# Mask factors and powers shared with ScalarE, fewer spare products, slot products earlier, and loads held to three in line

## What was changed

ScalarE computes half of the mask factors (four heads) and the inputs of the powers' scan; VectorE computes the other half, scans each half by itself and waits for ScalarE's in between. The spare products of TensorE read a tile of zeros that VectorE sets first, ten ahead of the first scores in place of seven, and none in place of four after them. Loads of q, k, v wait so that at most three are in line. In the second expert tile the slot products and what VectorE makes of them come ahead of the second half of the upward products, and the transposes of the gathered rows one step earlier.

```diff
@@ loads, SyncE
             def load_qk(n):
+                if n >= 3:
+                    sp.wait_ge(kv_in[(n - 3) % (U * B)], 16 * ((n - 3) // (U * B) + 1))
                 sp.dma_start(qk_t[:, n % (U * B)], qk_cols[n]).then_inc(qk_in[n % (U * B)], 16)
             def load_kv(n):
+                if n >= 1:
+                    sp.wait_ge(qk_in[n % (U * B)], 16 * (n // (U * B) + 1))
                 sp.dma_start(kv_n[:, n % (U * B)], kv_rows[n]).then_inc(kv_in[n % (U * B)], 16)
@@ ScalarE
             act.dma_start(qk_t[:, 0], qk_cols[0]).then_inc(qk_in[0], 16)
+            act.wait_ge(ident_ok, 1)
+            nc.scalar.activation(spare[:, :], ident[:, 0:1], ACT.Copy, scale=ident[:, 0:1])
+            act.wait_ge(after_ok, 1)
+            act.wait_ge(lam_in, 16)
+            for h in range(PAIRS):
+                ins = nc.scalar.activation(mask_mul[:, h, :], after[:, :], ACT.Copy, scale=lam_sb[:, h:h + 1])
+            ins.then_inc(mask_half, 1)
+            pair_lam = lam_sb[:, H:H + PAIRS].unsqueeze(2)
+            act.wait_ge(pow_zero, 1)
+            nc.scalar.copy(pow_mul[:, :, 1:C], pair_lam.broadcast_to([P, PAIRS, C - 1]))
+            nc.scalar.copy(pow_one[:, :, 0:1], pair_lam).then_inc(pow_set, 1)
@@ VectorE
+            nc.vector.memset(zeros[:, :], 0.0).then_inc(zeros_ok, 1)
...
-            link(nc.vector.tensor_tensor(mask_mul[:, :, :], after[:, :].unsqueeze(1).broadcast_to([P, H, C]),
-                                         lam_sb[:, 0:H].unsqueeze(2).broadcast_to([P, H, C]), ALU.mult))
-
-            nc.vector.tensor_tensor_scan(flat(dmask), flat(mask_mul), flat(mask_one), 0.0, ALU.mult, ALU.add).then_inc(mask_ok, 1)
+
+            def mask_scan(hs):
+                return nc.vector.tensor_tensor_scan(flat(dmask[:, hs, :]), flat(mask_mul[:, hs, :]), flat(mask_one[:, hs, :]), 0.0,
+                                                    ALU.mult, ALU.add)
+
+            own = slice(PAIRS, H)
+            link(nc.vector.tensor_tensor(mask_mul[:, own, :], after[:, :].unsqueeze(1).broadcast_to([P, H - PAIRS, C]),
+                                         lam_sb[:, own].unsqueeze(2).broadcast_to([P, H - PAIRS, C]), ALU.mult))
+            mask_scan(own)
+            dve.wait_ge(mask_half, 1)
+            mask_scan(slice(0, PAIRS)).then_inc(mask_ok, 1)
 
             def decay_powers():
-                pair_lam = lam_sb[:, H:H + PAIRS].unsqueeze(2)
-                dve.wait_ge(pow_zero, 1)
-                nc.vector.tensor_copy(pow_mul[:, :, 1:C], pair_lam.broadcast_to([P, PAIRS, C - 1]))
-                link(nc.vector.tensor_copy(pow_one[:, :, 0:1], pair_lam))
+                dve.wait_ge(pow_set, 1)
                 nc.vector.tensor_tensor_scan(flat(qpow), flat(pow_mul), flat(pow_one), 0.0, ALU.mult, ALU.add).then_inc(qpow_ok, 1)
...
             result(0, 0, early_scale[:, 0:1])
-            hidden_lo(0, 1)
-            relu_half(1)
             dve.wait_ge(slot_mm, 1)
             link(nc.vector.tensor_reduce(slot_sum[:, :], bank[7][:, 0:2 * NTAB].rearrange("p (c t) -> p t c", c=2), AX.X, ALU.add))
             nc.vector.tensor_scalar(slot_tok[:, :], slot_sum[:, :], float(N), None, ALU.add).then_inc(slots_ok, 1)
+            hidden_lo(0, 1)
+            relu_half(1)
             hidden_lo(1, 1)
@@ TensorE
             def keep_clock(count):
...
-                    nc.tensor.matmul(bank[7][:, 0:P], ident[:, :], ident[:, :], start=True, stop=True)
+                    nc.tensor.matmul(bank[7][:, 0:P], zeros[:, :], zeros[:, :], start=True, stop=True)
...
                         unit_qk(i, sl + 1, first)
-                        if first and sl == 0:
-                            keep_clock(4)
...
-            pe.wait_ge(ident_ok, 1)
-            keep_clock(7)
+            pe.wait_ge(zeros_ok, 1)
+            keep_clock(10)
             unit_qk(0, 0, True)
...
             hidden_T(0, 1)
-            e_upward(wts, 1, range(J // 2, J))
-
-
             pe.wait_ge(pos_ok, 1)
             for n in range(NT):
                 last = nc.tensor.matmul(bank[7][:, 0:2 * NTAB], in_slot[:, n, :], tok_in[:, n].rearrange("p c t -> p (c t)"),
                                         start=(n == 0), stop=(n == NT - 1))
             last.then_inc(slot_mm, 1)
+            e_upward(wts, 1, range(J // 2, J))
             pe.wait_ge(e_y, 1)
             pe.wait_ge(elo, early_count(1, PIECES - 1))
             e_downward(wts, range(1), 1)
             hidden_T(1, 1)
-            e_downward(wts, range(1, 7), 1)
+            e_downward(wts, range(1, 6), 1)
             pe.wait_ge(xs_in[0], 16)
             transposes(XS, xs[:, 0, :], xs_tr)
-            e_downward(wts, range(7, K2), 1)
+            e_downward(wts, range(6, K2), 1)
```

More of the change, by code:

```diff
@@ L143, in build @@
         after = new("after", [P, C])
+        spare = new("spare", [P, 1])
         XB = 2 * J * BW * 4
@@ L172, in build @@
         ident = new("ident", [P, P])
+        zeros = new("zeros", [P, P])
         tri = new("tri", [P, P], BF16)
@@ L253, in build @@
             sem(s) for s in ("ident_ok", "after_ok", "pow_zero", "consts_ok", "mask_ok", "qpow_ok"))
+        mask_half, pow_set, zeros_ok = sem("mask_half"), sem("pow_set"), sem("zeros_ok")
         qdec_ok = sem("qdec_ok")
```

## The program it belongs to

```python
Dmask = np.where(rel >= 0, lam[:, None, None] ** rel[None, :, :], 0.0)
for b in range(nb):
    intra = np.einsum('bhic,bhjc->bhij', qb, kb) * Dmask[None]
    intra = np.einsum('bhij,bhjd->bhid', intra, vb)
    inter = np.einsum('bhid,bhde->bhie', qb * lam_pow[None], kv_state)
    out[:, :, sl] = intra + inter
    kb_dec = kb * rev_pow[None]
    kv_state = lam_block[None, :, None, None] * kv_state + np.einsum('bhsd,bhse->bhde', kb_dec, vb)
...
h = np.maximum(x @ w_in, 0.0)
x = h * h @ w_out
...
logits = x @ w_gate
e_idx = np.argmax(logits, axis=1)
gate_w = probs[np.arange(N), e_idx]
eom = 1.0 / (1.0 + np.exp(-(x @ w_output_gate)))
for e in range(E):
    mask = e_idx == e
    h = np.maximum(x[mask] @ w1[e], 0.0)
    ye = h @ w2[e]
    out[mask] = gate_w[mask, None] * eom[mask, e, None] * ye
```

## Where the time went without the edit

| | before |
|---|---|
| median of 3 runs (lowest to highest) | 525.15 us (525.14 to 525.72) |
| the profiled execution's own time | 525.36 us |
| its span | 523.6 us |
| TensorE (PE) busy | 513.9 us, 98% |
| VectorE (DVE) busy | 273.2 us, 52% |
| ScalarE (ACT) busy | 199.7 us, 38% |
| GpSimd (POOL) busy | 72.4 us, 14% |
| chain of waits, share on PE | 96% |
| DMA share from 5 to 8 us, from 20 to 30 us | 1.01, 1.00 |

### Its profile

The page is one execution under the profiler, slowest core; times in us unless marked ns, Lnnn a source line. Parts: engine busy times, 40 slices in busy tenths (PEclk is TensorE's granted clock), DMA queues, the critical chain, the costliest instruction groups (busy, mean ns, idle before and its releaser), DMA issues.

```text
span 523.6 us, 8871 instructions
## 1 busy us (share of the span) xinstructions
PE 513.9 (98%) x2980; PEld 423.1 (81%) x2981; DVE 273.2 (52%) x452; ACT 199.7 (38%) x322; POOL 72.4 (14%) x80
## 2 busy tenths in 40 slices
PE   7999999999999999999999999999999999999995
PEld 7887888888878888887888887878888888888884
DVE  7766544453322222243567555745766757994222
ACT  1445444333321222243334343126372728762121
POOL 7860000000000000000000200221212122222000
PEclk9999999999999999999999999999999999999998
DMA  8982422310400000091223317252938374951000
GB/s 333 401 300 71 152 82 95 107 61 26 156 1 0 2 0 1 36 326 41 82 89 112 125 62 251 90 176 77 316 112 283 128 271 156 368 210 42 26 20 2
DMA packets 27221, 67.89 MB, mean 130 GB/s; under 512 B 3185, under 2 KB 3313, under 8 KB 27189
## 3 DMA queue, kind: packets, MB, share of 16 engines
q1 hardware_dynamic: 24404, 59.33, 32.7%
q0 software_dynamic: 2640, 7.61, 4.1%
q10 hardware_dynamic: 144, 0.52, 0.3%
HBM read 59.05 MB, written 9.44 MB: 131 GB/s over the span
## 4 chain that ended last, share of the span: by engine, by line
PE 96%; DVE 2%; DMA 1%; issue 0%; POOLq 0%; ACT 0%; DVEq 0%
PE bank L1143 25%; PE bank L1228 25%; PE bank L1317 17%; PE bank L1304 17%; PE bank L1117 5%; PE bank L1191 2%; PE bank L1128 2%; PE bank L1181 1%; PE bank L1203 1%; PE bank L1251 1%; DMA lam_sb<-in_lam 1%; DVE sc L745 0%; DVE dmask L730 0%; DVE mask_mul L727 0%; POOLq L68 0%
## 5 line engine op out<-in xcount | busy, mean ns | idle before, releaser
L1143 PE MATMUL bank<-x,win 128*128 128x512 f32 x576 | 139.5, 392 | 0.0
L1228 PE MATMUL bank<-wout,hsplit 128*128 128x512 f32 x576 | 137.4, 389 | 0.0
L1143 PEld LDWEIGHTS bank<-x,win 128*128 128x128 f32 x576 | 107.2, 188 | 23.8 <-issue 2.0
L1228 PEld LDWEIGHTS bank<-wout,hsplit 128*128 128x128 f32 x576 | 108.1, 188 | 22.4
L1317 PE MATMUL bank<-wexp,h2T 128*128 (+1 forms) x384 | 97.6, 400 | 0.0
L1304 PE MATMUL bank<-wexp,xsT 128*128 (+1 forms) x384 | 95.0, 395 | 0.7 <-DVE xsT L896 0.7
L1304 PEld LDWEIGHTS bank<-wexp,xsT 128*128 128x128 f32 x384 | 70.6, 188 | 15.0 <-DVE xsT L896 1.1
L1317 PEld LDWEIGHTS bank<-wexp,h2T 128*128 128x128 f32 x384 | 69.5, 188 | 14.6 <-issue 2.4
L911 DVE TENSOR_TENSOR hsplit<-sq_h,hsplit 128x512 fp32r<-128x512 f32 x48 | 33.2, 692 | 78.9 <-ACT hsplit L618 78.7
L906 DVE TENSOR_TENSOR sq_h<-bank,relu_h 128x512 f32<-128x512 f32 x48 | 33.1, 690 | 58.7 <-ACT relu_h L609 58.7
L618 ACT CAST hsplit<-sq_h 128x512 fp32r<-128x512 f32 x48 | 29.8, 621 | 87.6 <-PE bank L1228 81.7
(11 more groups left out here) (179 smaller groups left out, 375.5 us busy)
## 6 DMA issues: line engine op xcount, KB each, us to landing
raw_e<-in_moe_w SPq DMA_DIRECT2D x64, 512.0 KB, 4.9
kv_n<-in_kv_rows SPq DMA_DIRECT2D x12, 512.0 KB, 6.4
qk_t<-in_qk_cols SPq DMA_DIRECT2D x11, 512.0 KB, 6.3
raw_in<-in_moe_w_in SPq DMA_DIRECT2D x16, 256.0 KB, 2.9
raw_out<-in_moe_w_out SPq DMA_DIRECT2D x16, 256.0 KB, 2.6
x_rows<-y_sb SPq DMA_DIRECT2D x12, 256.0 KB, 2.7
x_early<-y_sb SPq DMA_DIRECT2D x8, 256.0 KB, 2.9
qk_t<-in_qk_cols ACTq DMA_DIRECT2D x1, 512.0 KB, 3.4
```

Source lines behind the costliest of these rows:

```text
L1143: last = nc.tensor.matmul(bank[kt % 2][:, :], win[:, kt, a, j, :], x[:, blk, c, j, :], start=(j == 0 and (a, c) == THREE[0]), stop=(j == J ...
L1228: last = nc.tensor.matmul(bank[4 + r][:, :], hsplit[:, kt % 2, a, r * P:(r + 1) * P], wout[:, kt, c, :], start=(kt == 0 and (a, c) == THRE ...
```

## Timing with the edit

New time over old: 1.015, so slower.

| | before | after |
|---|---|---|
| median (lowest to highest), 5 runs each | 525.71 us (525.14 to 525.83) | 533.28 us (531.97 to 534.52) |
| the profiled execution's own time | 525.36 us | 531.97 us |
| its span | 523.6 us | 530.2 us |
| chain of waits: share on PE, on DMA | 96%, 1% | 89%, 8% |
| DMA rate, 16 to 32 us | 386 GB/s | 301 GB/s |

The change made the kernel slower: the ratio is 1.015, with a 95% interval of 1.0135 to 1.0166. The profiled execution is the fastest of the five after, so its span shows 6.6 us of the 7.6 us between the medians.

A forecast was written before the change was run, and what follows sets the result against it. The prediction took TensorE to bound the kernel, busy 98% of the span, so a change pays only where TensorE waits. Sum: 525.15 - 1.0 (start) - 0.2 (first routed tile) = 523.9 us, range 523.0 to 525.0 us.

The forecast's parts named there:

- a load needs about 2 us besides its transfer: Under the hold of three loads in line: each load was taken to need about 2 us beyond its transfer.
- up to 0.5 us: With units starting 1.0 to 1.6 us earlier, the fifth q, k load may come this late under the hold.
- The rival named in the prediction: Held-back loads empty the DMA queue; TensorE waits some 0.8 us for each of four q, k loads: about 527.1 us.
- The gain at the start: Start of the kernel: ScalarE's share shortens VectorE's chain and the state copy comes about 2 us earlier; put at 1.0 us.
- the 1.4 us that ScalarE was to take off VectorE: At the start, ScalarE making the powers' inputs takes 1.4 us out of VectorE's chain before kv.
- Ten spare products ... with nothing lost: Before the first scores: ten on zeros start earlier than seven did on ident and end near 5 us, costing nothing.
- the 0.2 us that were forecast: First routed tile: about 0.4 us of a 0.7 us wait goes, 0.2 us comes back; net 0.2 us gained.
- The wait of 0.7 us there: First routed tile: TensorE waits 0.7 us for xsT; about 0.4 us of it was to go.
- the 1.2 us summed for the start and the slots: The whole forecast gain: 1.0 us at the start and 0.2 us in the first routed tile.

## Review

### Why the prediction was wrong

The main cause of the measured 533.28 us is the hold of the q, k, v loads at three in line. With the hold put alone into the kernel before, it took 532.31 us against 525.32 us; with the hold alone taken out of the changed kernel, it took 525.32 us, the same as the kernel before. With four loads in line in place of three the changed kernel took 526.24 us.

- **The step that failed: "a load needs about 2 us besides its transfer", so the hold costs "up to 0.5 us".** By that term a load under the hold would land some 1.3 + 2 = 3.3 us after its issue and three in line would be enough. The trace of the changed kernel shows mostly 5.3 to 5.9 us from the issue of one load to that of the one that it releases. Three loads of 512 KB in 5.5 us are 286 GB/s, and a unit then takes 3.7 us to load where TensorE works it off in 3.18 us. From 16 to 32 us the rate was 386 GB/s before, 405 GB/s in the changed kernel without the hold, 365 GB/s with four in line and 301 GB/s with three; TensorE needs 330 GB/s. The page of before had the warning: its loads landed a median of 6.3 to 6.4 us after their issue while the DMA engines were at 1.00, which at some 400 GB/s is about 2.5 MB, or five loads in line. Three was well under what ran. The first to come late was not the fifth q, k load, as foreseen, but the third unit's k, v load, for which TensorE waited 1.70 us.
- **What stood behind the held loads was left out.** The MLP's first weights are issued by the same engine, SyncE, after the last k, v load. Their issue moved from 33.5 to 42.5 us, and TensorE stood 2.06 us ahead of the MLP's first product. The sum had no term for it.
- **The clock was left out.** After that standstill the granted clock was 0.57 of 2.4 GHz for 4 us, and twelve products took 4.58 us in place of 3.02 us. With eight spare products put into that gap they took 3.03 us at a granted clock of 1.00. The Trainium skill, in "TensorE: Matmul & The Clock Gate", under "What's actually happening", says that "the default state is throttled, and activity releases the throttle"; these rows agree.
- **The rival named in the prediction, an empty DMA queue with four waits of 0.8 us and 527.1 us, came nearest,** with the held-back loads as its cause, but it had a third of the size. It counted waits for q, k loads alone; those for k, v loads, the late weights and the clock were not in it. Nor was the queue empty: the DMA engines were still at a share of 0.87.
- **The gain at the start was right in direction, and in part for another reason.** In the changed kernel the second unit's state products moved from 13.36 to 11.78 us, and GpSimd's constants ended earlier too, as the scan became two shorter ones. But of the 1.4 us that ScalarE was to take off VectorE, a copy of 128x4 made 1.06 us, and it took only 0.16 us in the kernel before with the hold, where GpSimd did not work beside it; there these products moved to 12.55 us without ScalarE's share. The start was sized at 1.0 us gained. With the hold taken out and seven spare products, the fifth unit's scores came 1.08 us earlier and had to wait 0.53 us for their load, at 405 GB/s: in that trace the rate of the loads sets the limit and not VectorE.
- **"Ten spare products ... with nothing lost" held in some executions only.** In the changed kernel's trace they ended at 4.98 us; in those without the hold and with four loads in line they ran at their slow pace until 5.8 us, and the first scores began 0.8 us later. That this costs time at the end is not shown: without the hold, 0.2 us of it were left at the fifth unit against the trace with seven, and that execution with ten was the fastest of its kernel, 524.23 us.
- **The slot products gained the 0.2 us that were forecast:** from 6.8 us late at the MLP's first downward product, the changed kernel was 6.6 us late at the first routed tile. The wait of 0.7 us there went whole and not by 0.4 us, so more came back than foreseen; where, was not taken apart.

The Trainium skill, in "DMA: Bandwidth & Descriptors", under "Anatomy of one DMA — SWDGE (gpsimd) path", fits one DMA issued by GpSimd as a fixed 2.0 us plus its bytes at 436 GB/s; carried over to a load of 512 KB, that makes an estimate of 2.0 + 1.2 = 3.2 us. The loads here are issued by ScalarE and SyncE. The run's first, issued by ScalarE with little ahead of it, took 3.4 us, which is near. The loads with three in line landed a median of 4.9 us (q, k) and 5.3 us (k, v) after their issue, and there the measurement decides.

Two things stay open. Why a load under the hold takes 5.5 us and not 3.9 us (three transfers at the 405 GB/s of the kernel without the hold) was not taken apart; the rows show the DMA engines at a share of 0.87 at 301 GB/s against 0.99 at 386 GB/s, so they stood idle for part of it and were slower while busy. And the changed kernel without the hold scattered from 524.23 to 527.25 us, while its one trace is of the fastest execution and shows 1.1 us gained over the kernel before's trace; where the others lost it, no trace here shows. The kernel before scatters too, from 524.45 to 525.75 us beside it. So of the 1.2 us summed for the start and the slots, the medians without the hold show between nothing and 0.65 us.

### What to carry to other kernels

How many loads must be in line can be estimated from the profile before. The median time from issue to landing times the rate is what is in flight, here five loads. What the consumer takes per microsecond times that landing time is what ought to be: here 0.33 MB per us times 6.3 us, which is 2.1 MB or four loads of 512 KB. Four gave 365 GB/s, three 301 GB/s. A cap below that slows the whole stream, and here 1.6 us won ahead of it were gone within 4 us. A wait put ahead of an issue holds back all that is issued behind it on the same engine, here the next stage's weights. A standstill of TensorE is priced with the slower products after it, here 1.6 us after one of 2.06 us. And before an instruction's time is counted as work that another engine can take over, look at what ran beside it: here a copy of 1.06 us was one of 0.16 us.

### What the runs showed of the hardware

- The rate of the stream fell with the number of 512 KB loads in line: 405 GB/s with no limit beyond the four slots of each kind, 365 GB/s with four, 301 GB/s with three (changed kernel, 16 to 32 us).
- TensorE's granted clock fell to 0.57 (over 4 us) after a standstill of 2.06 us, and to 0.77 and then 0.50 after one of 3.92 us; after one of 0.84 us it stayed at 1.00. The same twelve products took 4.58 us after the first and 3.00 us after the last.
- A copy of 128x4 by VectorE took 1.06 us when it started beside a GpSimd instruction of 1.06 us, and 0.16 us when GpSimd waited. A select of GpSimd on 1x64 took 2.30 us beside a scan of VectorE of 2.29 us, and 1.23 us beside one of about 1.2 us. The traces show the two together; no run changed this alone.
- At the start of the run the pace of the same spare products changed at a time that differs between executions of the same TensorE instructions: ten took 3.84 us in one trace and 4.64 us in another, while the profile's granted clock read 1.00 from the first microsecond in both.
